# First batch of a fused attention and SoLU kernel: a new order, other PSUM banks, and no query and key tiles turned in advance

**Trace summary.** The page is one execution under the profiler, slowest core; times in us unless marked ns, Lnnn a source line. Parts: engine busy times, 40 slices in busy tenths (PEclk is TensorE's granted clock), DMA queues, the critical chain, the costliest instruction groups (busy, mean ns, idle before and its releaser), DMA issues.

```text
span 901.5 us, 18748 instructions
## 1 busy us (share of the span) xinstructions
PE 876.4 (97%) x7170; PEld 792.1 (88%) x7170; DVE 646.7 (72%) x1054; ACT 460.5 (51%) x1129; POOL 263.8 (29%) x308
## 2 busy tenths in 40 slices
PE   6899999999999999999999999999999999999998
PEld 5778988898888989899888888888799999999998
DVE  4768768787666778857685545554898887979784
ACT  5667555656565554537674555545754333333331
POOL 2474355465241453550122333223510000000000
PEclk8999999999999999999999999999999999999999
DMA  9965265554644474477733333333996434354341
GB/s 194 192 147 159 73 181 162 178 173 135 176 131 133 121 231 149 155 262 286 268 114 138 129 118 129 136 140 109 352 371 237 151 102 157 96 162 140 118 141 47
DMA packets 143496, 148.56 MB, mean 165 GB/s; under 512 B 91194, under 2 KB 102970, under 8 KB 142394
## 3 DMA queue, kind: packets, MB, share of 16 engines
q1 hardware_dynamic: 130272, 102.12, 37.3%
q0 software_dynamic: 7920, 38.94, 12.5%
q10 hardware_dynamic: 5226, 6.44, 2.2%
HBM read 89.92 MB, written 57.54 MB: 164 GB/s over the span
## 4 chain that ended last, share of the span: by engine, by line
PE 83%; DMA 5%; DVE 5%; ACT 3%; POOL 2%; issue 1%; SPq 1%; ACTq 0%; POOLq 0%; DVEq 0%
PE banks L1408 25%; PE banks L1147 25%; PE banks L1099 20%; PE banks L1114 3%; PE banks L1073 3%; PE banks L1044 2%; PE banks L991 2%; PE banks L1052 2%; PE banks L1090 2%; ACT prob L1497 1%; DMA xs_raw<-x_scratch 1%; POOL x_mix L897 1%; DMA x_mix<-x_scratch 1%; DMA x_mix_scratch<-x_mix 1%; DVE prob L1806 1%
## 5 line engine op out<-in xcount | busy, mean ns | idle before, releaser
L1408 PE MATMUL banks<-vs,gs 128*128 128x256 f32 x2016 | 242.8, 283 | 0.9 <-DMA vs<-v_split_scratch 0.8
L1408 PEld LDWEIGHTS banks<-vs,gs 128*128 128x128 f32 x2016 | 242.2, 192 | 1.6 <-DVE gs L1771 1.1
L1147 PE MATMUL banks<-xs,ws 128*128 128x512 f32 x1008 | 230.6, 390 | 0.5 <-ACT part L1550 0.2
L1147 PEld LDWEIGHTS banks<-xs,ws 128*128 128x128 f32 x1008 | 188.2, 188 | 41.6 <-issue 1.9
L1728 ACT CAST gs<-gs_raw 128x1792 fp32r<-128x1792 f32 x48 | 81.4, 1697 | 124.0 <-DVE gs_raw L2104 124.0
L1099 PE MATMUL banks<-y_t,w_out 128*128 128x384 f32 x768 | 141.1, 338 | 0.0
L1099 PEld LDWEIGHTS banks<-y_t,w_out 128*128 128x128 f32 x768 | 133.1, 188 | 0.8
L1099 PE MATMUL banks<-w_in,x_t 128*128 128x512 f32 x480 | 114.8, 395 | 1.1 <-DVE solu L1853 1.1
L1099 PEld LDWEIGHTS banks<-w_in,x_t 128*128 128x128 f32 x480 | 88.7, 188 | 19.9 <-DVE solu L1853 1.3
L2104 DVE TENSOR_TENSOR gs_raw<-gs_raw 128x256 f32<-128x256 f32 x192 | 82.2, 429 | 31.8 <-DMA gs_raw<-g_scratch 26.7
L1771 DVE TENSOR_TENSOR gs<-gs_raw,gs 128x1792 fp32r<-128x1792 f32 (+2 forms) x50 | 97.5, 1953 | 0.0
(11 more groups left out here) (104 smaller groups left out, 1012.7 us busy)
## 6 DMA issues: line engine op xcount, KB each, us to landing
g_scratch<-part SPq DMA_DIRECT2D x96, 256.0 KB, 2.0
gs_raw<-g_scratch SPq DMA_DIRECT2D x45, 512.0 KB, 4.0
x_scratch<-x_out ACTq DMA_DIRECT2D x32, 192.0 KB, 3.8
out_dram<-o_stage SPq DMA_DIRECT2D x11, 512.0 KB, 5.7
q_in<-in_q_dram SPq DMA_DIRECT2D x28, 192.0 KB, 3.0
v_split_scratch<-v_split POOLq DMA_DIRECT2D x3, 1792.0 KB, 7.6
ws<-w_split_scratch SPq DMA_DIRECT2D x21, 256.0 KB, 6.2
vs<-v_split_scratch SPq DMA_DIRECT2D x3, 1792.0 KB, 10.2
```

Of the source, the lines that this page charges most:

```text
L1147: mm = pe.matmul(ps, ws[:, W_OF[i], a, kc, :], xs[g][X_OF[i]][:, m, kc, :], start=(fresh and x == 0), stop=(x == len(passes) - 1), skip_gr ...
L1408: mm = pe.matmul(m_ps[i][:, s, :], gs[x][:, a, G_OF[i], s * P:(s + 1) * P], vs[p][:, m, V_OF[i], :], start=(p == 0 and s == 0 and y == 0), ...
```

**Timings so far.**

| what | value |
|---|---|
| median of three runs | 902.93 us |
| profiled execution, and its span | 903.32 us, 901.5 us |
| PE busy over the span | 876.4 us (97%) |
| DVE, ACT busy over the span | 646.7 us (72%), 460.5 us (51%) |
| 0 to 25 us: PE, DVE, ACT busy, PE clock, DMA share | 17.08, 11.69, 11.68 us, 0.86, 0.97 |
| 25 to 50 us: the same | 22.55, 17.51, 17.51 us, 1.00, 0.83 |
| 50 to 75 us: the same | 22.43, 18.88, 16.43 us, 0.93, 0.65 |
| 75 to 100 us: the same | 24.04, 19.05, 15.76 us, 1.00, 0.47 |
| 340 to 360 us (batch 3): PE busy | 20.00 of 20 us |
| DVE maximum over h (128 x 1024), mean of one | 1221 ns |
| first w_out product of the kernel | starts at 79.87 us |

**Reference program.**

```python
# chunked attention: 4 batches, 8 heads, 768 positions, 64 wide; chunks of 32
for c in range(nc):
    q_c = q[:, :, c_start:c_end]
    k_full = concat([mem_k, k[:, :, l_start:r_end]])     # 8 memory rows, 16 left, 32 own, 8 right
    a = softmax(scale * q_c @ k_full.T)
    out[:, :, c_start:c_end] = a @ v_full
x = out.transpose(0, 2, 1, 3).reshape(3072, 512)
# first block
h = x @ w_in                                             # 512 -> 1024
solu = h * softmax(h)
ln = (solu - mean) / sqrt(var + 1e-06) * g_ln
x = ln @ w_out                                           # 1024 -> 512
# second block
h = x @ w_in2                                            # 512 -> 2048
out = (h * clip(h + 3, 0, 6) / 6) @ w_out2
```

**Patch.** The last four tiles are turned in batch 3 like the others, where only 96 rows of k are new and the rest is copied from the tile before; the loads, 32 transposes, eight ScalarE copies and eight stores of the ahead path go. Tile 1's scores get banks 6 and 7. The h of m = 1 and m = 3 lies in banks 5 and 6, of the others in 4 and 5. The attention output moves to bank 7 and the w_out output to bank 6. The first batch has a new order on all engines, with more dummy products (35 for 25), weights loaded by GpSimd only once k of tile 1 is there, and a wait for `solu(3)` at its end.

```diff
-        h_ps = banks[:, 4:6, :].rearrange("p b n -> p (b n)")
-        ahead_ps = banks[:, 7, :]
-        av_ps = banks[:, 6, 0:KD * TQ]
-        x2_ps = banks[:, 7, 0:TOK]
+        second_score_ps = banks[0:TQ, 6:8, :].rearrange("p b (h n) -> p (b h) n", n=NK)
+        av_ps = banks[:, 7, 0:KD * TQ]
+        x2_ps = banks[:, 6, 0:TOK]
+        def hidden_banks(m):
+            return (5, 6) if m in (1, 3) else (4, 5)
+        def scores_of(n):
+            return second_score_ps if n == 1 else score_ps
...
-                if is_ahead(n):
-                    return
                 pe.wait_ge(q_in_here[s], 16 * (TILES // 2 * b + t // 2 + 1))
                 turn(turn_ps[0], q_in[:, s], TQ)
...
-            pool.wait_ge(q_in_here[0], 16)
+            pool.wait_ge(k_in_here[1], kv_here(0, 1))
...
+                if n < 2:
+                    pe.wait_ge(score_cleared, 2 * n + 2)
                 else:
-                    pe.wait_ge(sexp_done, 2 * n)
+                    pe.wait_ge(sexp_done, 2 if n == 2 else 2 * n)
...
 # TensorE, first_batch: the head
                 turn_q(1, early_ps[0])
-                scores(0, True)
-                pe.wait_ge(qk_copied, 2)
+                scores(0)
                 turn_k(1, early_ps[1])
-                keep_busy(4)
-                scores(1, False)
                 pe.wait_ge(qk_copied, 3)
                 turn_q(2, early_ps[0])
-                keep_busy(2)
-                pe.wait_ge(qk_copied, 4)
+                scores(1)
                 turn_k(2, early_ps[1])
+                keep_busy(11, 3)
+                scores(2)
                 turn_half(0, 0)
...
 # m = 1: its second half comes first, before solu of m = 0
+                hidden_part(1, 2)
+                turn_half(3, 1)
+                hidden_part(1, 3)
...
+                pe.wait_ge(solu_done, 1)
                 hidden_part(1, 0)
                 hidden_part(1, 1)
-                hidden_part(1, 2)
-                hidden_part(1, 3)
...
-                pe.wait_ge(ahead_copied, 2)
-                turn_ahead_q(1)
...
 # its end
+                scores(7)
+                pe.wait_ge(y_lo_done, 5)
                 turn_half(6, 0)
-                pe.wait_ge(qk_copied, 16)
+                pe.wait_ge(y_lo_done, 6)
                 turn_half(6, 1)
...
                 attend(0, 6, False)
-                pe.wait_ge(y_lo_done, 5)
-                pe.wait_ge(y_lo_done, 6)
-                pe.wait_ge(ahead_copied, 8)
+                pe.wait_ge(solu_done, 4)
```

More of the change, by code:

```diff
@@ L78, in attention_solu_hardswish @@
     VFIRST = 2
-    AHEAD = 4
     PIECES = 4
@@ L117, in attention_solu_hardswish @@
         w_later = at("w_later", 112, [P, 6, PIECE], F32)
[L118 to L123, removed]
         X_AT = [[8 * i for i in range(7)],
@@ L170, in attention_solu_hardswish @@
         score_ps = banks[0:TQ, 0:2, :].rearrange("p b (h n) -> p (b h) n", n=NK)
+        second_score_ps = banks[0:TQ, 6:8, :].rearrange("p b (h n) -> p (b h) n", n=NK)
         turn_ps = [banks[:, 2, :], banks[:, 3, :]]
-        h_ps = banks[:, 4:6, :].rearrange("p b n -> p (b n)")
-        ahead_ps = banks[:, 7, :]
         early_ps = [banks[:, 4, :], banks[:, 5, :]]
-        av_ps = banks[:, 6, 0:KD * TQ]
-        x2_ps = banks[:, 7, 0:TOK]
+        av_ps = banks[:, 7, 0:KD * TQ]
+        x2_ps = banks[:, 6, 0:TOK]
         acc_ps = [banks[:, g, :] for g in range(3)]
-        side_ps = [banks[:, x, :] for x in (3, 6, 7)]
+        side_ps = [banks[:, x, :] for x in (3, 7, 6)]
         two_ps = [banks[:, x, :] for x in (4, 5, 4)]
-        M_BANK = {1: 1, 2: 6, 6: 5, 7: 2, 4: 7, 5: 4, 3: 0}
+        M_BANK = {1: 1, 2: 7, 6: 5, 7: 2, 4: 6, 5: 4, 3: 0}
         m_ps = {i: banks[:, M_BANK[i], :].rearrange("p (s n) -> p s n", s=2) for i in M_BANK}
-        q_dram = nc.dram_tensor("q_ahead_scratch", [AHEAD, P, KD, TQ], F32).ap()
-        k_dram = nc.dram_tensor("k_ahead_scratch", [AHEAD, P, KD, NK], F32).ap()
         x2_dram = nc.dram_tensor("x2_scratch", [KD, P, T], F32).ap()
@@ L217, in attention_solu_hardswish @@
         qk_turned = sem("qk_turned")
[L218 to L221, removed]
         qk_copied = sem("qk_copied")
@@ L360, in attention_solu_hardswish, with hidden_ps @@
         IDENT_READY, THREE_READY, HALF_READY = 2, 3, 4
[L363 to L370, removed]
+        def hidden_banks(m):
+            return (5, 6) if m in (1, 3) else (4, 5)
+        def hidden_ps(m):
+            x, y = hidden_banks(m)
+            return banks[:, x:y + 1, :].rearrange("p b n -> p (b n)")
+        def scores_of(n):
+            return second_score_ps if n == 1 else score_ps
         def is_joined(n):
-            return n >= TILES and n % TILES > 0 and not is_ahead(n)
+            return n >= TILES and n % TILES > 0
         def k_loads(n):
-            if is_ahead(n):
-                return 1
             return PIECES if is_joined(n) else window_loads(n // TILES, n % TILES)
@@ L467, in load_q @@
                 n = TILES * b + t
-                if n >= 2 and is_ahead(n - 2):
-                    sp.wait_ge(scores_done, 2 * n - 2)
-                elif n >= 2:
+                if n >= 2:
                     sp.wait_ge(qk_turned, 2 * n - 3)
-                if is_ahead(n):
-                    sp.dma_start(q_back[t % 2][:, :, :], q_dram[n - NA + AHEAD]).then_inc(q_in_here[t % 2], 16)
-                    return
                 sp.dma_start(q_in[:, t % 2], q[b, :, TQ * t:TQ * (t + 1), :].rearrange("h s d -> s h d")
@@ L479, in load_k @@
                 n = TILES * b + t
-                if n >= 2 and is_ahead(n - 2):
-                    sp.wait_ge(scores_done, 2 * n - 2)
-                elif n >= 2:
+                if n >= 2:
                     sp.wait_ge(qk_turned, 2 * n - 2)
-                if is_ahead(n):
-                    sp.dma_start(k_back[t % 2][:, :, :], k_dram[n - NA + AHEAD]).then_inc(k_in_here[t % 2], 16)
-                    return
                 if is_joined(n):
@@ L749, in _ @@
             pool.wait_ge(fixed_ready, HALF_READY)
-            pool.wait_ge(q_in_here[0], 16)
+            pool.wait_ge(k_in_here[1], kv_here(0, 1))
             def first_batch():
                 load_weights(0)
+                load_weights(1)
                 high_weights(0)
-                load_weights(1)
                 load_weights(2)
+                load_weights(3)
                 high_weights(1)
-                load_weights(3)
+                high_weights(2)
+                high_weights(3)
                 load_gain()
-                high_weights(2)
                 load_weights(4)
-                high_weights(3)
+                load_weights(5)
+                load_weights(6)
                 scale_weights(4)
                 high_weights(4)
+                scale_weights(5)
+                load_weights(7)
+                root_of(0)
                 low_weights(4, 0)
-                load_weights(5)
+                normal_of(0)
                 low_weights(4, 1)
[L768 to L772, removed]
+                high_weights(5)
+                scale_weights(6)
                 low_weights(4, 2)
                 low_weights(4, 3)
-                high_weights(5)
-                scale_weights(6)
                 high_weights(6)
+                root_of(1)
+                normal_of(1)
                 low_weights(5, 0)
-                root_of(1)
                 low_weights(5, 1)
-                normal_of(1)
                 low_weights(5, 2)
@@ L784, in first_batch @@
                 low_weights(6, 0)
+                low_weights(6, 1)
                 scale_weights(7)
[L786 to L789, removed]
                 root_of(2)
                 normal_of(2)
+                low_weights(6, 2)
+                high_weights(7)
+                low_weights(6, 3)
                 low_weights(7, 0)
@@ L1025, in turn_qk, with scores @@
                     turn(turn_ps[1], k_in[:, s], NK)
[L1027 to L1031, removed]
-                else:
[L1033 to L1037, removed]
-                    pe.wait_ge(sexp_done, 2 * n)
+            def scores(n):
+                pe.wait_ge(qk_copied, 2 * n + 2)
+                q_of, k_of = q_t, k_t[n % 2 if n > TILES else 0]
+                if n < 2:
+                    pe.wait_ge(score_cleared, 2 * n + 2)
+                else:
+                    pe.wait_ge(sexp_done, 2 if n == 2 else 2 * n)
                 for x in range(HB):
@@ L1043, in scores @@
                             r = slice(D * e, D * e + D)
-                            mm = pe.matmul(chunk_cols(score_ps[rows, HB * e + x, :], c), q_of[r, x, rows],
+                            mm = pe.matmul(chunk_cols(scores_of(n)[rows, HB * e + x, :], c), q_of[r, x, rows],
                                            chunk_cols(k_of[r, x, :], c), start=True, stop=True, skip_group_check=True)
@@ L1057, in turn_probs @@
                 for half in range(2):
-                    if behind_qk and not is_ahead(n + 1):
```

(177 more changed lines are left out.)

158 lines of the change are left out of this document (41 added, 117 removed).

**Outcome.** The edit saved 0.65% of the run time.

The changed kernel took 895.29 us (median of seven runs, 893.85 to 902.33) beside 902.4 us for the kernel before (median of seven, 898.87 to 909.05). The ratio is 0.9935, with a 95% interval of 0.9909 to 0.9962: 5.9 us less by the ratio, between 3.4 and 8.2. The forecast was 898.5 us. The profiled execution took 897.93 us with a span of 896.1 us, 5.4 us under the span before.

A forecast was written before the change was run, and what follows sets the result against it. TensorE was taken to bound nearly the whole kernel, with slack only in the first batch. The terms -3.3 + 2.4 - 4.5 + 1.0 = -4.4 us gave 898.5 us, range 892 to 905 us.

The forecast's parts named there:

- The ahead turns leave the first batch: First batch: four tiles' q and k turns go, giving back 3.3 us at most, since some of them filled waits.
- The same turns in batch 3: Batch 3, where TensorE has no slack: the same four tiles' turns cost 2.4 us, fully on the path.
- The waits: First batch: tile 1's own banks, the order and the second h remove an estimated 4.5 us of waits.
- The second pair for h: First batch: the second h in banks 5 and 6 hides part of the solu wait, within the 4.5 us.
- The new wait for solu(3): End of the first batch: a wait behind a maximum, an exponential and other VectorE work, estimated 1 us.
- The other side: First batch: ScalarE and VectorE set the pace, waits only move; about 908 us; slower by over 0.5%: 0.15.
- Its second half: First batch: later weights, waiting for k of tile 1 on busy DMA queues, hold up the first h; 3 us of waits.

**Why the prediction was right, and where its reasons were not.**

The forecast was 898.5 us, 4.4 us less than the 902.93 us it started from. Measured were 895.29 us beside 902.4, 5.9 us less by the ratio of 0.9935 (interval 3.4 to 8.2 us). The direction and the size hold. Of the reasons, some hold and some do not, and misses cancel, so part of the nearness is luck: the forecast had 6.8 us gained in the first batch and 2.4 lost in batch 3. In the profiled executions it was 8.6 us gained up to the first w_out product, 0.7 lost right behind it, 1.8 gained in batch 1, 1.9 lost in batch 3 and 2.3 lost at the start of the second block and after it.

**The main cause.** The first batch has fewer waits under its new order with both bank changes: the first w_out product starts at 71.27 us for 79.87, 8.6 us earlier. Of these, 2.0 come with the ahead turns, which batch 3 takes back, and 6.6 with order and banks. Under the new order both bank changes are needed: with tile 1's scores put back in the shared banks 5.7 us of the head and the whole gain were lost, with one pair of banks for h 10.4 us and more than the gain. The table has that start and the total of each kernel (the kernel before took 901.8 to 902.4 us beside them):

| order | ahead path | tile 1's scores | h | first w_out product | total |
|---|---|---|---|---|---|
| old | yes | shared banks | one pair | 79.9 us | 902.4 us |
| old | no | shared | one pair | 77.9 us | 902.81 us |
| old | no | own banks | one pair | 76.8 us | 900.64 us |
| new | no | shared | one pair | 89.9 us | 915.08 us |
| new | no | own | one pair | 81.7 us | 906.75 us |
| new | no | shared | two in turn | 77.0 us | 902.93 us |
| new | no | own | two in turn | 71.3 us | 895.29 us |

The new order places products of the next h straight behind those of the last, and with one pair of banks PE waits 8.2 us for three solus. It issues tile 1's scores ahead of tile 0's exponentials, and without own banks the 2.97 us wait is followed by one of 3.86 us for k of tile 4. With both, none of them is left. The old order with two pairs for h was not run, since its trace has no wait for a solu in the first batch to remove.

**The ahead turns leave the first batch: predicted -3.3 us at most, measured -2.0.** With the ahead path alone taken out the first w_out product came 2.0 us earlier. The bound was named as one, because some turns filled waits. They did: the waits for x_t grew from 1.0 to 2.3 us.

**The same turns in batch 3: predicted +2.4 us, fully on the path.** The PE time is right, 4 x 0.61 us. Measured were 1.9 us: the lead over the kernel before fell from 9.6 to 7.7 us in batch 3, and from 2.1 to 0.2 us with the ahead path alone taken out. That PE had no slack there was read from a stretch of 20 us without waits, 340 to 360 us; waits of 0.40 us for a probability tile and 1.14 us for a solu lay 5 and 19 us behind its end, and they vanished, while 0.7 us of new waits came with the last turn.

**The waits: predicted -4.5 us.** In the first 110 us PE's listed waits fell from 13.7 to 7.5 us, by 6.2 us. About 2 us of that are covered by dummies rather than gone: with ten dummies out, a 2.06 us wait for a k copy shows in their place (all dummies behind the first 8 us took 7.9 us for 5.8 before). That leaves about 4.2 us, near the estimate. Its reason held only in part. It put the gain down to own banks for tile 1's scores, read from 5.5 us of waits behind exponentials. In the old order those banks removed 5.4 us of such waits and 5.3 us of waits for q, k and v loads took their place, so the head won 1.1 us, though the whole kernel came out at 900.64 us, 0.4% below the same kernel with shared score banks. With the new order, which also issues the loads differently, they are worth 5.7 us of the head. ScalarE did get its work sooner, as the prediction said: it was busy 15.85 of the first 25 us for 11.68.

**The second pair for h: "hides part of the wait for solu".** This step was wrong for the kernel before, which shows no wait for a solu in its first 110 us: other work lay between. The banks hide nothing old. They let the new order drop that work from between, and with one pair under the new order the first w_out product comes 10.4 us later.

**The new wait for solu(3): predicted +1 us, measured 0.41 us.**

**A term that was missing: the second block.** In the profiled execution the second block starts with waits of 1.25 us for split x and 1.30 us for a ScalarE copy, which the kernel before hardly had (its product line there waited 0.5 us in all, for 3.0 after). They explain most of the way from 7.7 us at the end of attention to 5.4 us at the end. The same line waited for 0.5 to 3.3 us in the profiles of the six variants, so its mean is not settled.

**The other side.** The rival was that the new order only moves waits, with 908 us. Under the new order it is what happens with one pair of h banks (906.75 us) or with neither bank change (915.08 us). Its second half, that weights held back until k of tile 1 would delay the first h, did not come: the first w_in product started at 27.61 us for 30.70 before. Whether holding them back helps was not tried alone.

**Another term that was missing: the clock.** In the profiled kernel before, the granted clock was 0.50, the lower of its two levels, from 12.6 to 16.0 us, right behind the 2.65 us wait for exponentials, and from 122 to 125 us, behind a wait of 1.23 us for a probability tile. In the changed kernel it was 1.00 in the first 25 us, and also from 111 to 116 us behind a wait of 0.92 us for the same thing; the 1.8 us gained in batch 1 lie there. It had such stretches of its own (0.83 on average from 20 to 30 us, 0.50 from 70 to 72 us behind three waits of 0.4 to 0.8 us), and the second is the 0.7 us lost at the first w_out products.

Over whole executions the mean granted clock was 0.998 in the seven of the changed kernel and 0.994 in 44 of the kernel before. Among 25 of these, the one at 0.991 took 904.46 us and the one at 0.998 took 898.68, so 0.001 goes with 0.8 us. By that, an estimated 3 of the 5.9 us go with the higher clock. How much of the higher clock follows from the waits that are gone was not separated. The dummies, 35 for 25, are a rival only in part excluded: with ten of them left out the clock of the first 25 us stayed at 1.00 (0.86 before) and the first w_out product came at 70.0 us, so those ten do not make the head shorter; but the mean clock of the ten executions was 0.995 and their median 898.28 us, and whether the ten dummies hold the clock up over the whole stays open.

**What to carry to other kernels.**

A buffer that frees a wait is worth what the next thing in line allows: list what each engine and the load queue would wait for once the wait is gone, before pricing it. An order and its buffers are one change: an order that keeps other work between two users of a bank needs no second bank, and one that brings them together needs it, so testing the order alone can show a loss (915.08 us here) where both bring a gain. Work moved out of a busy stretch into a slack one, or back, is priced at both ends, and here both were worth about 2 us. A wait can cost more than its length: look at the granted clock right behind it.

**What was not expected of the hardware and the queues.**

A delay early in an ordered load queue grew on its way. Tile 1's scores 2.9 us later (12.49 for 9.55 us) put tile 2's v 3.2 us later and k of tile 4 2.3 us later into the queue; PE then stood 3.86 us for that k, 8.0 us after the last of its four loads was issued (35.97 - 27.96 us), while weight loads shared the DMA engines. In the changed kernel the same k was turned without a wait 5.1 us after its issue.

After PE had stood idle for 4.13 us, six products of 128x512 took 2.93 us, and six in the same trace that followed other work 1.65 us. That is 1.8 times as long, and the granted clock of that stretch, 39.3 to 42.2 us, was 0.50, the lower of the two levels, 1.2 for 2.4 GHz. So the wait cost an estimated 1.3 us more than its length. A wait of 1.23 us, at 120 us in the kernel before, was also followed by a clock of 0.50: 16 attention products took 1.55 us there for 0.88 elsewhere.
